# First-stage high halves made by ScalarE a tile later, and product banks handed on one by one

### What is the reference?

```python
# recurrence over 768 steps, for 4 x 8 heads, state 40 x 40
for t in range(S):
    y[:, :, t] = np.einsum('bhd,bhde->bhe', rt, state)
    Sa = np.einsum('bhde,bhe->bhd', state, at)
    state_decay = state * wt[:, :, None, :] - np.einsum('bhd,bhe->bhde', Sa, bt)
    state = state_decay + np.einsum('bhd,bhe->bhde', vt, kt)
# x: 3072 tokens x 320
h = np.maximum(np.maximum(x @ w1, x @ w2), x @ w3)       # 768 wide
x = h @ w_out                                            # 320 wide
h = x @ w_in                                             # 2048 wide
g = h * np.tanh(np.log1p(np.exp(h)))
return g @ w_out2
```

### What does the change do?

VectorE computes the last maximum of a tile once, into h_t. ScalarE copies h_t to hh at the start of the next tile (for the sixth tile at the start of `x2`), and GpSimd makes the low half behind it. The first tile of `x2` waits for each of its banks by itself. The last tile of `x2` and of `down` signals each bank as its products are done, ScalarE evicts each on its own signal, and the two halves of the output are stored each behind its own copy.

```diff
--- before.py
+++ after.py
@@ -125,7 +125,7 @@
         s_const, s_zero = (ctx.enter_context(nc.semaphore(n)) for n in ("s_const", "s_zero"))
         raw_landed = [sem(f"raw_landed{i}") for i in range(RAW)]
         w_landed = [sem(f"w_landed{i}") for i in range(WR)]
-        wh_ok, wl_ok, gl_ok, hl_ok = sem("wh_ok"), sem("wl_ok"), sem("gl_ok"), sem("hl_ok")
+        wh_ok, wl_ok, gl_ok, hh_ok, hl_ok = sem("wh_ok"), sem("wl_ok"), sem("gl_ok"), sem("hh_ok"), sem("hl_ok")
         hi_cut, lo_cut = sem("hi_cut"), sem("lo_cut")
         st_landed = [sem(f"st_landed{q}") for q in range(2)]
         a_landed = [sem(f"a_landed{q}") for q in range(2)]
@@ -140,8 +140,8 @@
         p_ru, e_ru, p_y, e_y, scat = (sem(n) for n in ("p_ru", "e_ru", "p_y", "e_y", "scat"))
         xh_ok, x_cut = sem("xh_ok"), sem("x_cut")
         p1, e1c, e1m, e1 = (sem(n) for n in ("p1", "e1c", "e1m", "e1"))
-        e2h, e2 = sem("e2h"), sem("e2")
-        p3, m_g, p_c, e4, stored = sem("p3"), sem("m_g"), sem("p_c"), sem("e4"), sem("stored")
+        p2, e2h, e2 = sem("p2"), sem("e2h"), sem("e2")
+        p3, m_g, p_c, p4, e4, stored = sem("p3"), sem("m_g"), sem("p_c"), sem("p4"), sem("e4"), sem("stored")
 
         block = ctx.enter_context(nc.Block())
 
@@ -335,9 +335,9 @@
                 if kind == "rv" and g + 1 < NS:
                     load_v(g + 1)
                 if kind == "store":
-                    sp.wait_ge(e4, g * TT + TT)
                     r0 = (g // (UNITS // BP)) * 2 * S + (g % (UNITS // BP)) * PB
                     for t in range(TT):
+                        sp.wait_ge(e4, g * TT + t + 1)
                         sp.dma_start(out[r0 + t * S:r0 + t * S + PB, :], yo[:, t, :]).then_inc(stored, 16)
 
             load_dec(0)
@@ -431,16 +431,20 @@
                 if (kind, g, x) == ("h", 0, (1, 0)):
                     for n in range(WS):
                         low_chunk(n)
-                if kind == "h" and x[1] == 2:
-                    n = g * M1 + x[0]
-                    pool.wait_ge(e1, n + 1)
-                    pool.tensor_tensor(hl[:, x[0], :], h_t[:, n % HR, :], hh[:, x[0], :], ALU.subtract).then_inc(hl_ok, 1)
+                if kind == "h" and x[1] == 0 and x[0] > 0:
+                    low_h(g, x[0] - 1)
+                if kind == "x2" and x[0] == 0:
+                    low_h(g, M1 - 1)
                 if kind == "up":
                     n = g * M2 + x[0]
                     pool.wait_ge(m_g, n + 1)
                     pool.tensor_tensor(gl[:, n % M2 % GT, :], gr[:, n % GR, :], gh[:, n % M2 % GT, :], ALU.subtract).then_inc(gl_ok, 1)
                 if kind in ("x2", "down") and chunk(kind, g, x[0]) + WS < UNITS * CH:
                     low_chunk(chunk(kind, g, x[0]) + WS)
+
+            def low_h(u, m):
+                pool.wait_ge(hh_ok, u * M1 + m + 1)
+                pool.tensor_tensor(hl[:, m, :], h_t[:, (u * M1 + m) % HR, :], hh[:, m, :], ALU.subtract).then_inc(hl_ok, 1)
 
             def low_chunk(n):
                 pool.wait_ge(wh_ok, n + 1)
@@ -608,16 +612,18 @@
                     final = in_halves(o, w_hi[name], w_lo[name], x_hi, x_lo, m)
                     final.then_inc(p1, 1)
                 if kind == "x2":
-                    if m == 0:
-                        pe.wait_ge(e1, u * M1 + M1)
                     pe.wait_ge(hl_ok, u * M1 + m + 1)
                     n = chunk("x2", u, m)
                     pe.wait_ge(wl_ok, n + 1)
                     for t in range(KT):
                         f = slice(t * PB, min(t * PB + PB, DM))
+                        if m == 0:
+                            pe.wait_ge((e1c, e1m, e1)[t], u * M1 + M1)
                         for i, (w_, h_) in enumerate(((wh, hh), (wl, hh), (wh, hl))):
                             final = nc.tensor.matmul(bank[P_E[t]][0:f.stop - f.start, 0:NT], w_[:, n % WS, f], h_[:, m, :],
                                                      start=(m == 0 and i == 0), stop=(m == M1 - 1 and i == 2))
+                        if m == M1 - 1 and t < KT - 1:
+                            final.then_inc(p2, 1)
                     final.then_inc(p_c, 1)
                 if kind == "up":
                     if m == 0:
@@ -636,6 +642,8 @@
                         for i, (g_, w_) in enumerate(((gh, wh), (gh, wl), (gl, wh))):
                             final = nc.tensor.matmul(bank[P_DOWN[t]][:, 0:DM], g_[:, m % GT, tok], w_[:, n % WS, :],
                                                      start=(m == 0 and i == 0), stop=(m == M2 - 1 and i == 2))
+                        if m == M2 - 1 and t < TT - 1:
+                            final.then_inc(p4, 1)
                     final.then_inc(p_c, 1)
 
             def run(kind, g, x):
@@ -718,8 +726,14 @@
                     act.wait_ge(p_c, n - WS + 1)
                 copy(wh[:, n % WS, :], wr[:, n % WR, :]).then_inc(wh_ok, 1)
 
+            def high_h(u, m):
+                act.wait_ge(e1, u * M1 + m + 1)
+                copy(hh[:, m, :], h_t[:, (u * M1 + m) % HR, :]).then_inc(hh_ok, 1)
+
             def experts(kind, u, m, j):
                 if kind == "h" and j == 0:
+                    if m > 0:
+                        high_h(u, m - 1)
                     if (u, m) == (0, 1):
                         for n in range(WS):
                             high_chunk(n)
@@ -727,9 +741,14 @@
                     act.wait_ge(hl_ok, max(u * M1 + m + 1 - HR, 0))
                     copy(h_t[:, (u * M1 + m) % HR, :], bank[P_E[3 * m % 3]][:, 0:NT]).then_inc(e1c, 1)
                 if kind == "x2":
+                    if m == 0:
+                        high_h(u, M1 - 1)
                     if m == M1 - 1:
-                        act.wait_ge(p_c, u * CH + M1)
                         for t in range(KT):
+                            if t < KT - 1:
+                                act.wait_ge(p2, u * (KT - 1) + t + 1)
+                            else:
+                                act.wait_ge(p_c, u * CH + M1)
                             half = slice(0, PB if t < 2 else REST)
                             copy(x2_hi[half, t, :], bank[P_E[t]][half, 0:NT]).then_inc(e2h, 1)
                     if chunk(kind, u, m) + WS < UNITS * CH:
@@ -745,8 +764,11 @@
                     final.then_inc(m_g, 1)
                 if kind == "down":
                     if m == M2 - 1:
-                        act.wait_ge(p_c, u * CH + CH)
                         for t in range(TT):
+                            if t < TT - 1:
+                                act.wait_ge(p4, u * (TT - 1) + t + 1)
+                            else:
+                                act.wait_ge(p_c, u * CH + CH)
                             copy(yo[:, t, :], bank[P_DOWN[t]][:, 0:DM]).then_inc(e4, 1)
                     if chunk(kind, u, m) + WS < UNITS * CH:
                         high_chunk(chunk(kind, u, m) + WS)
@@ -877,8 +899,6 @@
                     dve.wait_ge((e1c, e1m)[j - 1], u * M1 + m + 1)
                     dve.wait_ge(p1, u * (3 * M1) + 3 * m + j + 1)
                     h, o = h_t[:, (u * M1 + m) % HR, :], bank[P_E[(3 * m + j) % 3]][:, 0:NT]
-                    if j == 2:
-                        nc.vector.tensor_tensor(hh[:, m, :], o, h, ALU.max)
                     nc.vector.tensor_tensor(h, o, h, ALU.max).then_inc((e1m, e1)[j - 1], 1)
                 if kind == "x2" and m == M1 - 1:
                     for t in range(KT):
```

### What does the profiler show before the change?

The page is one execution under the profiler, slowest core; times in us unless marked ns, Lnnn a source line. Parts: engine busy times, 40 slices in busy tenths (PEclk is TensorE's granted clock), DMA queues, the critical chain, the costliest instruction groups (busy, mean ns, idle before and its releaser), DMA issues.

```text
span 1198.5 us, 50340 instructions
## 1 busy us (share of the span) xinstructions
PE 1132.5 (94%) x22344; PEld 1063.2 (89%) x22344; DVE 585.1 (49%) x1034; ACT 593.0 (49%) x1420; POOL 624.2 (52%) x703
## 2 busy tenths in 40 slices
PE   4677999999999999999999999999999999999998
PEld 3666999989999999998989999999999999999888
DVE  5665634644654643553563573464454465453120
ACT  2554365356355445545536535535635545545525
POOL 6654357257257356456446535625725725634737
PEclk9877999999999999999999999999999999999999
DMA  4553234142333333332323314313324233311312
GB/s 135 150 161 93 53 103 115 45 113 80 86 98 83 93 88 82 99 91 75 106 56 107 107 47 114 114 45 104 85 74 109 80 89 94 87 50 46 83 55 67
DMA packets 111064, 106.78 MB, mean 89 GB/s; under 512 B 51712, under 2 KB 93952, under 8 KB 110848
## 3 DMA queue, kind: packets, MB, share of 16 engines
q1 hardware_dynamic: 110848, 103.56, 31.3%
HBM read 95.65 MB, written 3.93 MB: 83 GB/s over the span
## 4 chain that ended last, share of the span: by engine, by line
PE 86%; DVE 5%; POOL 2%; DMA 2%; issue 1%; ACT 1%; SPq 0%; DVEq 0%; ACTq 0%; POOLq 0%
PE bank L592 35%; PE bank L460 19%; PE bank L637 14%; PE bank L619 6%; PE bank L484 3%; PE bank L477 3%; DVE t_b L815 2%; PE bank L500 2%; PE bank L490 2%; PE bank L566 2%; POOL w_in_lo L430 1%; PE bank L538 1%; DVE hh L881 1%; DVE room L882 1%; DMA room<-w 1%
## 5 line engine op out<-in xcount | busy, mean ns | idle before, releaser
L447 POOL TENSOR_TENSOR wl<-room,wh 128x320 fp32r<-128x320 f32 x264 | 236.5, 900 | 46.5 <-ACT wh L658 44.8
L441 POOL TENSOR_TENSOR gl<-room,gh 128x256 fp32r<-128x256 f32 x192 | 147.8, 772 | 131.5 <-ACT room L744 130.9
L815 DVE TENSOR_TENSOR t_b<-bank,level 128x512 bf16<-128x512 f32 x120 | 82.6, 688 | 231.7 <-PE bank L460 231.7
L437 POOL TENSOR_TENSOR hl<-room,hh 128x256 fp32r<-128x256 f32 x72 | 52.3, 726 | 258.8 <-DVE room L882 258.7
L658 ACT ACTIVATE wh<-room 128x320 fp32r<-128x320 f32 x264 | 124.0, 470 | 121.9 <-PE bank L637 47.0
L658 ACT ACTIVATE x_b<-bank 128x512 bf16<-128x512 f32 x120 | 71.7, 598 | 147.3 <-PE bank L460 146.0
L744 ACT ACTIVATE gh<-bank 128x256 fp32r<-128x256 f32 x192 | 73.9, 385 | 100.8 <-PE bank L592 100.2
L592 PE MATMUL bank<-x_hi,w_hi 128*128 128x256 f32 x648 | 118.5, 291 | 5.2 <-issue 3.8
L637 PE MATMUL bank<-wh,gh 128*128 128x320 f32 x384 | 122.0, 318 | 0.0
L637 PE MATMUL bank<-wl,gh 128*128 128x320 f32 x384 | 118.3, 308 | 0.0
L637 PE MATMUL bank<-wh,gl 128*128 128x320 f32 x384 | 118.2, 308 | 0.0
(11 more groups left out here) (122 smaller groups left out, 2632.4 us busy)
## 6 DMA issues: line engine op xcount, KB each, us to landing
room<-wo SPq DMA_DIRECT2D x264, 160.0 KB, 2.3
st<-bk SPq DMA_DIRECT2D x24, 512.0 KB, 4.5
dec<-wdec SPq DMA_DIRECT2D x24, 260.0 KB, 2.9
ak<-a_in SPq DMA_DIRECT2D x48, 128.0 KB, 4.2
r<-rv_in SPq DMA_DIRECT2D x24, 256.0 KB, 3.5
v<-rv_in SPq DMA_DIRECT2D x24, 256.0 KB, 3.1
tv<-vt_in SPq DMA_DIRECT2D x48, 80.0 KB, 2.7
vu<-vt_in SPq DMA_DIRECT2D x48, 80.0 KB, 2.8
```

Source lines behind the costliest of these rows:

```text
L437: pool.tensor_tensor(hl[:, x[0], :], h_t[:, n % HR, :], hh[:, x[0], :], ALU.subtract).then_inc(hl_ok, 1)
L441: pool.tensor_tensor(gl[:, n % M2 % GT, :], gr[:, n % GR, :], gh[:, n % M2 % GT, :], ALU.subtract).then_inc(gl_ok, 1)
L447: pool.tensor_tensor(wl[:, n % WS, :], wr[:, n % WR, :], wh[:, n % WS, :], ALU.subtract).then_inc(wl_ok, 1)
L815: nc.vector.tensor_tensor(t_b[:, :, :], pt(P_T), wide(level_mask[x]), ALU.mult).then_inc(e_t, 1)
```

### How long did it take before?

| | before |
|---|---|
| median of three runs | 1204.45 us |
| profiled execution | 1200.18 us, span 1198.5 us |
| granted TensorE clock, mean | 0.986 |
| TensorE busy | 1132.5 us (94%) |
| VectorE busy | 585.1 us (49%) |
| ScalarE busy | 593.0 us (49%) |
| GpSimd busy | 624.2 us (52%) |

### What did the forecast say?

TensorE was taken to bound the kernel. 5.5 us from the interleaved units and 1.7 us from the last unit made about 7 us, giving 1197.3 us, range 1193.0 to 1202.5 us.

### What happened to the run time?

Change in run time: -0.22%.

The changed kernel takes 1200.05 us (median of 20 runs, 1196.97 to 1203.62), the kernel before 1202.55 us in runs on the same chip (20 runs, 1199.41 to 1207.38). The ratio is 0.9978, with a 95% interval of 0.9968 to 0.9989: 2.5 us faster, or 0.2%.

The account below looks back on a forecast made before the run.

Parts of the forecast that it names:

- the last unit: Last unit, where nothing is interleaved: shorter waits at the middle product and second expert and a shorter tail save 1.7 us.
- what bounds the kernel: Whole span: TensorE, busy 94%, is the limit; VectorE's removed work counts only ahead of something TensorE waits for.
- the gain of the maximum: Eleven interleaved units: without the second maximum t_b starts about 0.33 us earlier; 5.5 us gained, at most 7.5.
- two places in a unit: Two of a unit's six first-stage portions end directly ahead of a t_b step with little TensorE work between; 0.34 us each.
- ScalarE's copies cost nothing: 72 added copies of about 0.4 us stand behind a portion's start, where ScalarE waits for the next product anyway; nothing charged.
- The way in which the prediction saw the time on the other side: ScalarE copies fall ahead of the matrix inverse's x_b and xt_b evictions; TensorE loses 0.3 us some fifty times, about 1212 us.
- GpSimd's subtraction moves a tile later and is needed only tiles later: GpSimd's low-half subtraction runs a tile later, but its result is needed only tiles later; no cost was put on it.
- The 0.92 us wait ahead of the middle product: Last unit, start of the middle product: this TensorE wait goes, because its first bank was given up long before.
- At the end 0.75 us were forecast: Tail of the last unit: one copy of 0.4 us and about 0.35 us of store issue leave it.
- The hand-over to the second expert: Last unit: TensorE waits 1.71 us, ScalarE is in a weight copy until 1161.74; early banks bring at most 0.1 us.
- The case given the best chance: Whole kernel: faster by over 0.5%, chance 0.58; within 0.5% had 0.37, slower by over 0.5% had 0.05.

### Why was the prediction right in its range and wrong in its sum?

**The measured outcome and its cause.** The change made the kernel 2.5 us faster (0.9978, 0.9968 to 0.9989), and not 7 us, because it holds two changes of nearly the same size and opposite sign. Taking the second maximum from VectorE gives 5 to 7 us: put back into a kernel that is otherwise free of the loss, it took the time from 1193.8 to 1200.5 us and TensorE's waits for t_b from 4.3 to 10.5 us. Moving the sixth tile's subtraction on GpSimd behind the group's r step costs about as much: moved back alone, it took the time from 1200.05 to 1193.8 us, and moved there alone in the kernel before it made that 8.4 us slower, both times with the 7.5 us of waits for the chunk conversions (wl) gone or come. Between the same two TensorE steps of the traces, ten units apart, the two are worth 5.1 to 5.8 us and 5.6 to 6.3 us. What is left is the gain in the last unit, 1.9 us.

**Right: what bounds the kernel.** The prediction took TensorE as the limit and counted VectorE's lost work only where it stood in front of a t_b that TensorE waits for. VectorE lost 25.9 us of busy time, and about a quarter of that is worth time.

**Right: the gain of the maximum.** It was put at 5.5 us, at most 7.5, from two places in a unit with 0.34 us each. The waits for t_b fell by 6.2 us; putting the maximum back cost 6.7 us by the medians and 5.5 us in ten interleaved units of the traces. Both places show as shifts of 0.34 and 0.33 us in the starts of TensorE's steps.

**Right: ScalarE's copies cost nothing.** The 72 copies into hh (0.42 us each) left the waits for x_b at 1.1 us (1.2 before), and with them in place and the subtraction back ahead the kernel was the fastest measured. The way in which the prediction saw the time on the other side, copies ahead of the inverse's evictions, did not come.

**Wrong: "GpSimd's subtraction moves a tile later and is needed only tiles later".** The second half is true and was the wrong question. Its result was not late for its own reader, but the instruction stood in front of others. For the first five tiles a tile later is still a place where GpSimd idles: from the second unit on it stood idle for 2.2 us or more ahead of each of these subtractions. For the sixth, "later" is the start of the middle product, and in the schedule the r step comes first: GpSimd makes x_b (1.54 us), then the subtraction, then three weight conversions, and TensorE's fourth tile of the middle product reads the first of those. Nothing was to spare there. Before, that tile started 1.17 us behind the start of the product ahead of it (ident), and 0.15 us behind the end of the first conversion, in each of ten units; in the last interleaved unit, where the conversion ended early, it started 0.85 us behind the ident product. So the conversions already held TensorE by 0.3 us a unit, which the list of waits does not show, as the modelled ends of matmuls (0.28 us long, where the next can start 0.12 us later) reach into it. With the subtraction there the tile started 1.84 us behind the ident product, and again 0.14 us behind the first conversion. That is 0.67 us in a unit, against a gain of 0.67 us in the same unit, so 959.21 us of interleaved units became 959.33 us. The rows that would have shown it are in the trace of the kernel before: the three conversions directly behind x_b, from 338.69 us, and the tile that starts at 340.16 us, right behind the first of them. The prediction priced the engines' work by its sum and by its reader, and read no timeline of GpSimd at the new place. This is the order of one engine's queue; the Trainium skill says the same of it, on the page PSUM — Partial Sum Buffer, section Engine vs sequencer instructions, that the queues of ScalarE, VectorE and GpSimd are strict FIFO. By that the subtraction delays what follows it whoever needs it, and the trace agrees: x_b's end to the end of the three conversions went from 2.96 to 3.64 us.

**Right: the last unit.** It was put at 1.7 us and gives 1.9 us, compared at the same pace of products: from its first product to the end it takes 59.39 us, and 61.27 us in the kernel before with nothing but the subtraction moved, which changes no order in the last unit. Against the profiled execution before, whose products started every 0.113 us there and not every 0.117 to 0.118 us, it looks like 1.43 us. The 0.92 us wait ahead of the middle product is gone, and that product starts 1.08 us earlier behind the first one (17.03 us, and 18.11 us in that same run). At the end 0.75 us were forecast, and from the last matmul's end to the end of the span it is 2.79 us where it was 3.56. The hand-over to the second expert, put at 0.1 us at most, still has 1.65 us of wait where it had 1.71, with ScalarE in a weight copy. Handing on the banks makes 1.3 of the 1.9 us (59.97 us with that alone); of the rest, the second maximum is worth 0.3 us (59.64 us with it put back, 59.34 us without).

**Range and chances.** 1200.05 us lies in the range of 1193.0 to 1202.5 us, 2.75 us above the forecast of 1197.3 us. Part of this nearness is luck. The forecast took about 7 us from 1204.45 us, a median of three runs that lies 1.9 us above the median of twenty; as a gain it missed by 4.7 us (7.2 for 2.5). The case given the best chance was a gain over 0.5%, and it is 0.2%. And nothing in the reasoning held a loss on GpSimd that would cancel the gain in the units. The last unit's 1.9 us explain most of the 2.5 us; the other 0.6 us are not placed. They are below what the traces can tell, since the first 150 us differ from one profiled execution to the next by more than that (the z step at 154.45 us before starts at 155.15 us after, and at 154.07 and 154.69 us in two other runs).

### What carries over to other kernels?

When an operation is moved later on an in-order engine, look at what stands behind it at the new place, and not only at who reads its result: a 0.73 us subtraction in a stretch with over 5 us of idle time was free, and the same subtraction one step later cost a unit 0.7 us. A change that moves several things should be priced by moving each alone; here two parts of 5 to 8 us hid behind a difference of 2.5 us. Two single profiles should be compared stage by stage only after a look at the pace of the same products in both: here one ran 26 us of its last unit 4% closer together, and hid 0.5 us of a gain. With the gain kept and the one operation put back, the kernel takes 1193.8 us.

### What did the runs show of the hardware beside this?

A subtraction on GpSimd with both inputs in SBUF took 0.73 us alone and 1.18 us where VectorE was multiplying two SBUF tiles (ak and cum, two instructions in 2.25 us) as it began. In the last interleaved unit that multiplication is missing. There x_b took 1.17 us for 1.54, the moved subtraction 0.73 us (at 1093.52 us), and TensorE's fourth tile came 0.18 us later behind the ident product than in the kernel before (1.03 us for 0.85), not 0.67 us; this is the eleventh unit, missing among the 10 waits. In the kernel before the same multiplication stretched the conversions (3.00 us for three, 2.54 us without it; the first 1.32 us for 0.87), so it is not what the change added; it is what had used up the slack. In the fastest kernel measured the fourth tile still starts 1.17 us behind the ident product in ten units; 1.17 less 0.85 gives an estimate of 0.3 us a unit that is left there. No run takes the multiplication away by itself, so its part rests on this one unit. The page SBUF — State Buffer of the Trainium skill, section Who interferes with whom, says that a VectorE instruction with two SBUF inputs contends with a GpSimd instruction that reads SBUF. The trace agrees in that the GpSimd instructions are the longer ones beside it; the spans on GpSimd are rough, so 0.45 us is a rough size.
